# Moving the gate product of a feed-forward layer from GpSimd to VectorE

### Which function is being tuned?

```python
# attention, for each token t: a decaying complex state
scale = min(mag, 0.999) / (mag + 1e-6)          # mag = |a|
S = (a * scale) * S + k[t] (x) v[t];  y[t] = q[t] @ real(S)
# feed-forward: x is 3072 x 384, w_a and w_b 384 x 1536, w_out 1536 x 384
x = ((x @ w_a) * (x @ w_b)) @ w_out
# experts: 8 of them, 384 x 1024 and 1024 x 384
do = x @ w_skip > 0;  e = argmax(x @ w_gate);  g = softmax(x @ w_gate)[e]
out = x + g * (relu(x @ w1[e]) @ w2[e]) where do, else x
```

### Which lines change?

ScalarE copies only the first up product's bank. VectorE multiplies that copy with the second bank straight from PSUM, and frees the bank by it. TensorE's second up product therefore waits for the gate product of the step before (`g_ready`), where it waited for ScalarE's second copy. The products are put at fixed places in VectorE's queue. GpSimd keeps only the scatters, all 21 in a row once routing allows. Routing of the first 21 tiles becomes three pieces, `choose`, `rank` and `fill`, put between products of the last slot.

```diff
-                    at_least("ab_copied", 2 * g - 1 + x)
+                    at_least(("a_copied", "g_ready")[x], g)
...
-                def gate(n, x):
+                def gate(n):
...
-                    if x == 0:
-                        at_least("g_ready", g - 1)
-                    act.wait_ge(s[("up_a", "up_b")[x]], g + 1)
-                    act.copy((asb, bsb)[x][:, n % 2], ps[:, (UP_A, UP_B)[x], 0:TG]).then_inc(s["ab_copied"], 1)
-                    if x == 1 and (has_att or f < NF1 - 1):
+                    at_least("g_ready", g - 1)
+                    act.wait_ge(s["up_a"], g + 1)
+                    act.copy(asb[:, n % 2], ps[:, UP_A, 0:TG]).then_inc(s["a_copied"], 1)
+                    if has_att or f < NF1 - 1:
...
+                def product(n):
...
+                    g = NF1 * u + n - LEAD
+                    if static and u == 0 and n == LEAD:
+                        dve.wait_ge(s["st_init"], 16 * (TILE // P))
+                    dve.wait_ge(s["up_b"], g + 1)
+                    dve.wait_ge(s["a_copied"], g + 1)
+                    if not isinstance(g, int) or g >= 2:
+                        dve.wait_ge(s["down_done"], g - 1)
+                    dve.tensor_tensor(gsb[:, n % 2], ps[:, UP_B, 0:TG], asb[:, n % 2], ALU.mult).then_inc(s["g_ready"], 1)
...
+                last = static and u == NU - 1
                 masked(0)
                 prep("newton", 2)
                 prep("scale", 0)
                 added(0)
+                product(0)
                 state(0)
                 low_part(0)
                 prep("scale", 1)
                 masked(1)
                 prep("scale", 2)
                 prep("scaled")
+                product(1)
                 added(1)
                 state(1)
                 prep("first_gates")
                 prep("pair_products")
                 low_part(1)
+                product(2)
                 masked(2)
                 prep("pair_sums")
                 added(2)
                 prep("next_pairs", 1)
+                product(3)
                 prep("next_pairs", 2)
                 low_part(2)
                 prep("next_pairs", 3)
                 prep("block_totals")
+                product(4)
                 prep("carry")
-                prep("spreads")
+                prep("spread", 0)
+                product(5)
+                if last:
+                    choose(0)
+                prep("spread", 1)
+                prep("spread", 2)
                 state(2)
-                prep("last")
+                product(6)
+                if last:
+                    rank(0)
+                prep("norm")
+                prep("factors", 0)
+                product(7)
+                prep("factors", 1)
+                product(8)
+                prep("factors", 2)
+                product(9)
+                if last:
+                    fill(0)
                 ahead("magnitude")
+                product(10)
                 ahead("newton", 0)
                 ahead("newton", 1)
+                product(11)
...
-            for batch in range(2):
-                route(batch)
+            slot(B, 0)
+            choose(1)
+            rank(1)
+            fill(1)
...
-            slots_of(slot, NU)(pool)
+            scatter(0, BATCHES[0][1])
```

More of the change, by code:

```diff
@@ L677, in slot @@
                     keys(0, 0)
-                gate(0, 0)
+                gate(0)
                 prep(inverse, 0)
@@ L681, in slot @@
                     keys(0, 1)
-                gate(0, 1)
                 prep(inverse, 1)
@@ L687, in slot @@
                 prep(inverse, 2)
-                gate(1, 0)
+                gate(1)
                 if has_att:
                     keys(1, 0)
-                gate(1, 1)
                 if has_att:
@@ L695, in slot @@
                     values(1)
-                gate(2, 0)
+                gate(2)
                 if has_att:
                     high_part(1)
-                gate(2, 1)
                 if has_att:
@@ L703, in slot @@
                     keys(2, 1)
-                gate(3, 0)
+                gate(3)
                 if has_att:
                     values(2)
-                gate(3, 1)
                 if has_att:
@@ L713, in slot @@
                 for n in range(LEAD, NF1):
-                    gate(n, 0)
+                    gate(n)
                     if n == LEAD + 1:
@@ L724, in slot @@
                         ahead(root, 0)
-                    gate(n, 1)
                     if n == LEAD + 1:
@@ L980, in factors, with views @@
                     dve.tensor_tensor(q[:, x], q[:, x], t0[:, x], ALU.mult).then_inc(s["q_made"], 1)
[L982 to L989, removed]
                 return {"magnitude": magnitude, "newton": newton, "scale": scale, "scaled": scaled, "first_gates": first_gates,
                         "pair_products": pair_products, "pair_sums": pair_sums, "next_pairs": next_pairs, "block_totals": block_totals,
-                        "carry": carry, "spreads": spreads, "last": last}
-            def route(batch):
+                        "carry": carry, "spread": spread, "norm": norm, "factors": factors}
+            def views(batch):
                 a, z = BATCHES[batch]
@@ L1008, in route, with choose @@
                 rev = rev1.rearrange("p (o e) -> p o e", o=1).to_broadcast([P, n, E])
+                return a, z, n, size, over, te, et, mx, do, off, gate, slot_, rev1, rev
+            def choose(batch):
+                a, z, n, size, over, te, et, mx, do, off, gate, slot_, rev1, rev = views(batch)
                 dve.wait_ge(s["lg_copied"], z)
@@ L1017, in route, with rank @@
                 dve.tensor_tensor(te(r_oh), te(r_oh), over(do), ALU.mult).then_inc(s["oh_ready"], 1)
+            def rank(batch):
+                a, z, n, size, over, te, et, mx, do, off, gate, slot_, rev1, rev = views(batch)
                 mark(dve.tensor_scalar(off, do, -float(NOWHERE), float(NOWHERE), ALU.mult, ALU.add))
@@ L1042, in route, with fill @@
                 dve.tensor_copy(slot_int[:, a:z], slot_).then_inc(s["slots_known"], 1)
+                if batch == 0:
+                    link(dve.tensor_tensor(cnt[:], et(r_inc)[:, :, n - 1], begin, ALU.subtract))
+                else:
+                    link(dve.tensor_tensor(r_sh, et(r_inc)[:, :, n - 1], begin, ALU.subtract))
+                    link(dve.tensor_tensor(cnt[:], cnt[:], r_sh, ALU.add))
+            def fill(batch):
+                a, z, n, size, over, te, et, mx, do, off, gate, slot_, rev1, rev = views(batch)
                 dve.wait_ge(s["ld_ids"], 16)
@@ L1050, in route @@
                     dve.tensor_copy(dst[:, :, DM + 1].bitcast(I32), ids[:, k]).then_inc(s["row_ready"], 1)
[L1051 to L1055, removed]
             def slot(b, par):
                 u, static = number(b, par)
-                if static and u >= NU:
-                    return
                 if static:
                     base[0] = 0
+                def product(n):
+                    if not (not static or u < NU if n >= LEAD else not static or u >= 1):
+                        return
+                    g = NF1 * u + n - LEAD
[6 more added lines that the diff above has]
+                    dve.tensor_tensor(gsb[:, n % 2], ps[:, UP_B, 0:TG], asb[:, n % 2], ALU.mult).then_inc(s["g_ready"], 1)
+                if static and u >= NU:
+                    for n in range(LEAD):
+                        product(n)
+                    return
                 this = preparation(u + 1, 1 - par) if not static or u < NU - 1 else {}
@@ L1177, in _ @@
                 first["next_pairs"](n)
-            for part in ("block_totals", "carry", "spreads", "last"):
+            for part in ("block_totals", "carry"):
                 first[part]()
+            for i in range(GRP):
+                first["spread"](i)
+            first["norm"]()
+            for i in range(GRP):
+                first["factors"](i)
             second = preparation(1, 1)
@@ L1215, in scatter @@
                     scatter_rows(pool, s, shared, slots, m)
[L1217 to L1227, removed]
             pool.memset(qk2[:, :, :, PAIR3], 0.0).then_inc(s["pads_ready"], 1)
@@ L1601, in build @@
             a_ready a_masked kt_ready kt_copied u_ready u_added z_ready y_ready y_copied xt_ready xt_copied
-            up_a up_b ab_copied g_ready down_done o_copied lg_copied
+            up_a up_b a_copied g_ready down_done o_copied lg_copied
             ld_ids rt rt_exp oh_ready rank_ready slots_known tables row_ready st_row
```

### What does the profiler show before the change?

The page is one execution under the profiler, slowest core; times in us unless marked ns, Lnnn a source line. Parts: engine busy times, 40 slices in busy tenths (PEclk is TensorE's granted clock), DMA queues, the critical chain, the costliest instruction groups (busy, mean ns, idle before and its releaser), DMA issues. The chain is left out here.

```text
span 988.2 us, 15646 instructions
## 1 busy us (share of the span) xinstructions
PE 906.8 (92%) x5620; PEld 793.0 (80%) x5620; DVE 677.9 (69%) x1421; ACT 377.8 (38%) x841; POOL 145.5 (15%) x142
## 2 busy tenths in 40 slices
PE   1976899999999999999999999999999992999997
PEld 0675788888888788888878888888888881999997
DVE  5967589779778967878797788779431104686671
ACT  5743025414522452453245235414222223454550
POOL 1000002101210210120111012102101454001101
PEclk9955579999999999999999999999999996999999
DMA  9808142143206122520612072001223624666640
GB/s 240 236 6 219 35 103 61 28 88 106 59 22 161 41 48 56 138 67 18 138 63 57 18 167 65 25 17 61 60 72 125 219 71 146 215 204 229 207 154 26
DMA packets 58388, 100.58 MB, mean 102 GB/s; under 512 B 8422, under 2 KB 50040, under 8 KB 58304
## 3 DMA queue, kind: packets, MB, share of 16 engines
q1 hardware_dynamic: 42064, 76.29, 28.2%
q10 hardware_dynamic: 13680, 18.68, 6.5%
q0 software_dynamic: 2560, 4.51, 1.2%
HBM read 82.32 MB, written 15.77 MB: 99 GB/s over the span
## 5 line engine op out<-in xcount | busy, mean ns | idle before, releaser
L362 PE MATMUL ps<-s_wo,s_gsb 128*128 128x393 f32 x576 | 205.0, 494 | 0.0
L1207 POOL TENSOR_TENSOR s_gsb<-s_asb,s_bsb 128x384 f32<-128x384 f32 x96 | 102.3, 1066 | 691.8 <-ACT s_bsb L625 691.8
L362 PEld LDWEIGHTS ps<-s_wo,s_gsb 128*128 128x128 f32 x576 | 106.3, 190 | 56.0 <-POOL s_gsb L1207 0.3
L346 PE MATMUL ps<-s_xh,s_wah 128*128 128x384 f32 x288 | 85.6, 406 | 2.3 <-DVE s_xl L1092 1.2
L625 ACT COPY s_asb<-ps 128x384 f32<-128x384 f32 x96 | 45.7, 476 | 96.3 <-PE ps L346 95.0
L346 PE MATMUL ps<-s_xh,s_wbh 128*128 128x384 f32 x288 | 69.9, 351 | 4.1 <-ACT s_bsb L625 3.7
L1085 DVE TENSOR_TENSOR s_att<-ps,con 128x512 f32<-128x512 f32 x48 | 30.9, 686 | 59.3 <-PE ps L387 59.3
L625 ACT COPY s_bsb<-ps 128x384 f32<-128x384 f32 x96 | 45.5, 474 | 58.1 <-PE ps L346 58.1
L346 PEld LDWEIGHTS ps<-s_xh,s_wah 128*128 128x128 f32 x288 | 50.8, 191 | 20.4 <-ACT s_asb L625 3.6
L346 PE MATMUL ps<-s_xh,s_wbl 128*128 128x384 f32 x288 | 66.3, 339 | 0.0
L346 PE MATMUL ps<-s_xl,s_wah 128*128 128x384 f32 x288 | 66.3, 338 | 0.0
(11 more groups left out here) (235 smaller groups left out, 1953.4 us busy)
## 6 DMA issues: line engine op xcount, KB each, us to landing
s_wo<-in_w_out ACTq DMA_DIRECT2D x95, 192.0 KB, 2.4
s_tp<-in_w SPq DMA_DIRECT2D x8, 1536.0 KB, 6.4
s_gim<-in_w SPq DMA_DIRECT2D x8, 1536.0 KB, 7.1
s_vt<-in_v_t SPq DMA_DIRECT2D x8, 576.0 KB, 6.4
out_rows<-s_x SPq DMA_DIRECT2D x21, 192.0 KB, 4.0
s_gim<-in_aim_t SPq DMA_DIRECT2D x16, 216.0 KB, 3.3
s_gre<-in_are_t SPq DMA_DIRECT2D x16, 216.0 KB, 4.4
s_qk<-in_k_t SPq DMA_DIRECT2D x16, 216.0 KB, 3.9
```

What stands on the lines that cost most here:

```text
L346: mm = pe.matmul(ps[:, bank, 0:TG], w_[:, c, f * P:(f + 1) * P], x_[:, of, c], start=(i == 0), stop=(i == len(products) - 1))
L362: mm = pe.matmul(ps[:, DOWN + t, 0:ROW_OUT], gsb[:, n % 2, t * P:(t + 1) * P], wo[:, f % WO_BUFS], start=(f == 0), stop=(f == NF1 - 1))
L1207: pool.tensor_tensor(gsb[:, x % 2], asb[:, x % 2], bsb[:, x % 2], ALU.mult).then_inc(s["g_ready"], 1)
```

### What were the times without the change?

| what | value |
|---|---|
| time, median of 3 | 987.08 us (985.4 to 988.15) |
| profiled execution: its own time, its span | 989.99 us, 988.2 us |
| PE busy | 906.8 us (92%) |
| PEld busy | 793.0 us (80%) |
| DVE busy | 677.9 us (69%) |
| ACT busy | 377.8 us (38%) |
| POOL busy | 145.5 us (15%) |

### Did it help?

Slower: a run takes 2.0% more time than it did.

The changed kernel takes 1006.27 us (median of 4, 1005.11 to 1008.29) against 987.16 us (985.40 to 988.15): ratio 1.0198, 95% interval 1.0176 to 1.0220. It is 19.1 us slower. The profiled execution took 1006.38 us, its span is 1004.6 us, 16.4 us more than the span of before.

The account below looks back on a forecast made before the run. TensorE was taken to bound the kernel where the change acts. Late products cost 19 us over seven slots, routing perhaps 2, earlier scatters give 1 back, on 987.16 us; forecast 1006 us, range 988 to 1018.

Parts of the forecast that it names:

- VectorE's load stays as it was: On VectorE, each product moved adds about 0.56 us and frees about 0.7 us of collisions with GpSimd; only the order changes.
- The product of step 6 comes 3.5 us late, that of step 7 no later by itself: In the slot read, product 6 ready near 509.0 against 505.45, 3.5 us late; product 7 near 515 against 511.38, 3.7 late.
- About 3.3 us in each of seven slots: In the seven slots with preparation, late products cost some 3.3 us each, 23 us, taken as 19 as other waits may shrink.
- Routing costs 2 us in the last slot, earlier scatters give 1 back: In the last slot, routing costs perhaps 2 us of waits for late products; earlier scatters give 1 us back.
- The other side, 980 us if VectorE came 4 us earlier by step 6: VectorE, freed of collisions and ScalarE waits, runs 4 us earlier by product 6; gaps close, 980 us; faster overall given 0.15.

### Why was the prediction right, and where its terms were off?

**The main cause.** The gate product was put on VectorE at places in its queue that are later than TensorE needs it. VectorE took its queue as it was written: the product of step 6 started at 518.15 us, right behind a state step, and TensorE, which needs that product before it may write the bank again, stood idle for 2.83 us. In the same slot it stood 1.27 us for the product of step 4. All such waits together were 17.9 us between 175 and 830 us. Moving only the state step behind later products took the kernel from 2.0% to 0.7% above the kernel before. Moving all late products brought the waits for them down to 0.7 us and the kernel to 1.0014 (0.9993 to 1.0034) of the kernel before, with VectorE as busy as ever (679.9 against 681.2 us). So it is the place in the queue, and not the work moved there. The 1.0014 contains the gain of the earlier scatters; in the middle slots that version is still 5.5 us longer than the kernel before, with 7.4 us of waits for ScalarE's copy of the first bank, which stood in ScalarE's queue behind squares that wait for a spread on VectorE.

**VectorE's load stays as it was: right.** The prediction had said that a product moved adds 0.56 us to VectorE and frees 0.7 us of collisions with GpSimd. Measured, 96 products added 53.4 us and the rest became 50.1 us cheaper, 0.52 us a product and not 0.7. With an idle multiplication given back to GpSimd, VectorE's same work took 46.7 us more and the kernel 1028.4 us. The Trainium skill, in "SBUF — State Buffer", section "Who interferes with whom", says that a VectorE instruction with two SBUF inputs contends with a GpSimd instruction that reads SBUF, for a port pair that only one of them can have at a time. The run with the idle multiplication agrees: three operations with both inputs in SBUF took 2.30 us for 1.49 us, and one of nine columns took 0.99 us for 0.16 us, ending with the multiplication.

**The product of step 6 comes 3.5 us late, that of step 7 no later by itself: right in the slot that was read.** The prediction had carried VectorE's work forward from the down products that start at 485.5 us in the kernel before and at 495.1 us in the changed one. Shifted by these 9.6 us, the third low part ended at 488.8 (forecast 489.0), the product of step 6 was ready at 509.1 (509.0) and that of step 7 at 515.1 (515). TensorE, itself late by then, came for the last one only at 516.0. The waits in this slot are 1.27 + 2.83 = 4.1 us, less 0.55 + 0.42 us of waits for ScalarE that the kernel before had: 3.1 us. The prediction had named only step 6; the first 1.27 us are spent at step 4, behind the block totals. Unnamed too was the clock, at 0.50 for 3 us behind the long wait, which costs 1.5 us more. Together 4.6 us, and that slot took 93.25 us where it took 88.66 before.

**About 3.3 us in each of seven slots: the sum came out by luck, two errors that cancel.** The slot read had a state step ahead of that product, which only every other slot has; the prediction carried its delay to all. Against that, it had left out the wait at step 4 and the clock. The three middle slots with the step lost 4.8, 4.6 and 4.5 us, the three others 1.8, 2.6 and 2.3 us, together 20.6 us. Up to the end of the first slot the changed kernel lost 0.5 us only: the slot took 1.1 us more, and began 0.6 us earlier. TensorE did wait 2.8 us for products there, but its clock rose earlier in that execution (0.57 and 0.93 in two stretches of about 45 us, against 0.54 and 0.91). That this hid the waits is a guess; no run was made to test it.

**Routing costs 2 us in the last slot, earlier scatters give 1 back: both mis-sized.** The last slot took 105.57 us with and without routing in pieces, so that cost nothing. Behind the last slot the changed kernel gained 4.6 us in place of 1. With earlier scatters as the only edit, the kernel before fell to 0.9954 (0.9933 to 0.9975) of its time, about 4.5 us. The sum of the spans is then 20.6 + 0.5 - 4.6, some 16.4 us, which is the measured difference of the two profiled executions. The medians are 19.1 us apart, as the profiled execution of the kernel before was 2.8 us above its median. How closely the forecast hit is luck too. Its own terms (19, 2 and -1) add up to 1007 and not 1006 us. And in the later rounds the kernel before took 988.7 to 990.5 us, against which the loss would be 16 to 18 us.

**The other side, 980 us if VectorE came 4 us earlier by step 6:** the change as made doesn't do that; it takes a new order of the products. That alone gave 990.5 us and not 980, since ScalarE's copies were next in line, stuck behind squares that wait for VectorE. With those moved too, and a low part that the third scores wait for moved ahead, 971.3 us were reached. Most of this gain has nothing to do with the change: the kernel before, with the earlier scatters and two such moves, takes 975.9 us.

**A rival: the bank is held too long.** The bank of the second up product is now held until the product is done, where a copy used to free it. With the copy back at its old place, and the product late as before, the kernel took 1011.7 us, no less than the 1006.3 us of the change. The late spreads held ScalarE for up to 5.59 us at a time (3.3 us in the kernel before), with the copy in its queue behind. What rules the rival out is the new order of the products: it holds the bank in the same way, and only 0.7 us of waits for the product are left.

### What carries over to other kernels?

When work moves to another engine that takes its queue in order, its own duration is the small question; list for each piece when its input is ready, when its consumer wants it, and what stands ahead of it in the new queue. Busy time told nothing here: 680 us of VectorE went with 1006, 990 and 971 us. Read more than one turn of a loop before multiplying a delay by the number of turns, and look whether the queues beside it (here ScalarE's) carry the same lateness further. Compare versions stretch by stretch: a gain behind the last slot (4.5 us here) can hide a loss in the loop.

### What did the hardware show beside that?

After each of the four waits of 2.5 to 2.8 us in the changed kernel matmuls followed at half the clock (0.50, three matmuls in 1.16 us, not 0.68), for 3 us in the slot read; after waits of 1.3 us and less in the same kernel they ran at full clock. The Trainium skill, in "TensorE: Matmul & The Clock Gate", section "Part 1: The HAM clock gate", says that the clock is set by how busy the array has been of late; the rows fit that. A wait's true price can so be half as much again as its length (2.83 us, and 1.5 us behind it). The length of the wait alone doesn't decide: in the run with the idle multiplication the matmuls right behind a wait of 2.53 us took 0.69 us for three, full speed. In the run with both copies a wait of 1.81 us was followed by a granted clock of 0.73 and 0.70 in the next two stretches of 3 us.

The first slot, in which the clock rises, varies between executions of the same code. It took 96.50 us in the kernel before and 98.06 us in the one whose only edit is in the last scatters, with a granted clock of 0.54 and 0.50 from 78 to 123 us. The six middle slots of both took 532.4 us.

An operation on GpSimd that no one waits for cost some 20 us of the kernel's time, with VectorE's busy time up by 46.7 us.
